# Softmax row factors to the layout of the outputs: through memory by DMA instead of through TensorE

**Profiler page.** One profiled execution on the slowest core, in us unless ns is written; L12 is line 12 of the kernel. 1 busy time (PEld: TensorE's weight loads), 2 busy tenths in 40 slices (PEclk: granted clock), 3 DMA queues, 4 the chain that ended last, 5 costly groups with the idle time before them and its releaser, 6 DMA issues.

```text
span 1038.3 us, 17308 instructions
## 1 busy us (share of the span) xinstructions
PE 968.9 (93%) x5660; PEld 820.0 (79%) x5660; DVE 476.9 (46%) x1282; ACT 437.4 (42%) x1114; POOL 152.6 (15%) x145
## 2 busy tenths in 40 slices
PE   7999999999988899999999999999969989899896
PEld 4787787878876688888888888889967878788775
DVE  5666666666666743221131131112165663655642
ACT  5666666666664323210111111111146565565562
POOL 5424324233230000000000000000042011020000
PEclk9999999999999899999999999999987999989997
DMA  8544453454300132400000000000000011111111
GB/s 197 140 111 114 114 124 85 112 123 104 94 19 21 39 114 92 102 1 1 1 1 1 0 1 1 1 1 1 1 23 23 11 37 41 28 33 39 42 46 45
DMA packets 90531, 54.10 MB, mean 52 GB/s; under 512 B 67280, under 2 KB 75472, under 8 KB 90480
## 3 DMA queue, kind: packets, MB, share of 16 engines
q1 hardware_dynamic: 89280, 53.13, 19.8%
q10 hardware_dynamic: 1200, 0.30, 0.1%
HBM read 34.46 MB, written 4.79 MB: 38 GB/s over the span
## 4 chain that ended last, share of the span: by engine, by line
PE 84%; DVE 5%; issue 5%; POOL 2%; ACT 2%; DMA 1%; SPq 0%; DVEq 0%; POOLq 0%; ACTq 0%
PE slot L760 10%; PE slot L762 10%; PE slot L761 10%; PE ptp L804 7%; PE ptp L760 7%; PE ptp L762 7%; PE ptp L761 7%; PE slot L784 5%; PE O L760 4%; PE O L761 4%; PE O L762 4%; PE slot L785 4%; PE slot L889 3%; PE slot L855 2%; POOL cut L631 1%
## 5 line engine op out<-in xcount | busy, mean ns | idle before, releaser
L1099 ACT ACTIVATE Pb<-biased,row_min 64x576 f32<-64x576 f32 (+4 forms) x240 | 145.1, 605 | 156.9 <-DVE row_min L1355 155.0
L1241 ACT ACTIVATE hhi<-ptp 128x512 fp32r<-128x512 f32 (+1 forms) x80 | 44.4, 555 | 326.3 <-PE ptp L762 326.3
L1537 DVE SCALAR_TENSOR_TENSOR hlo<-ptp,hhi 128x512 fp32r<-128x512 f32 (+1 forms) x80 | 51.0, 637 | 282.7 <-ACT hhi L1241 282.7
L804 PE MATMUL ptp<-identf,Pb 128*128 128x128 f32 (+1 forms) x720 | 115.7, 270 | 22.3 <-issue 19.5
L1355 DVE CUSTOM_DVE_ANT_0 biased<-slot,ncum 64x576 f32<-64x576 f32 (+4 forms) x160 | 86.5, 541 | 102.8 <-PE slot L788 85.5
L1366 DVE TENSOR_TENSOR PTlo<-ptp,PThi 128x320 fp32r<-128x320 f32 (+4 forms) x240 | 116.4, 486 | 11.4 <-ACT PThi L1112 10.1
L784 PE MATMUL slot<-QK 128*128 128x288 f32 (+4 forms) x288 | 103.2, 363 | 18.5 <-DVE QK L1405 9.9
L761 PE MATMUL ptp<-ulo,w1hi 128*128 128x512 f32 (+1 forms) x320 | 118.5, 370 | 0.0
L762 PE MATMUL ptp<-uhi,w1lo 128*128 128x512 f32 (+1 forms) x320 | 118.5, 370 | 0.0
L760 PE MATMUL ptp<-uhi,w1hi 128*128 128x512 f32 (+1 forms) x320 | 118.4, 370 | 0.0
L760 PE MATMUL slot<-hhi,w2hi 128*128 128x512 f32 (+1 forms) x320 | 117.9, 368 | 0.3 <-DVE hlo L1537 0.3
(11 more groups left out here) (163 smaller groups left out, 1782.9 us busy)
## 6 DMA issues: line engine op xcount, KB each, us to landing
KX<-QK SPq DMA_DIRECT2D x48, 288.0 KB, 4.0
ncum<-neg_cum SPq DMA_DIRECT2D x32, 288.0 KB, 3.7
qkn<-in_q SPq DMA_DIRECT2D x32, 128.0 KB, 2.8
vn<-in_v SPq DMA_DIRECT2D x32, 128.0 KB, 3.3
w1raw<-in_moe_w_ch SPq DMA_DIRECT2D x16, 256.0 KB, 2.8
w2raw<-in_moe_w_ch SPq DMA_DIRECT2D x16, 256.0 KB, 3.1
out<-osb SPq DMA_DIRECT2D x16, 256.0 KB, 2.0
qkn<-in_k SPq DMA_DIRECT2D x30, 128.0 KB, 2.5
```

The costliest lines, as they stand in the source:

```text
L804: last = pe.transpose(ptp[n % 2][:, j * w:(j + 1) * w], Pb[i][0:w, j * P:(j + 1) * P], identf[0:w, 0:w])
L1099: act.activation(Pb[i][0:w, 0:n], biased[0:w, m % 2, 0:n], ACT.Exp, bias=row_min[0:w, m % 10:m % 10 + 1], scale=-1.0, accum_out=row_sum[u] ...
L1241: act.activation(hhi[f % 2][:, 0:n], hidden_bank(c, f), ACT.Relu).then_inc(h_hi, 1)
L1537: dve.scalar_tensor_tensor(out=hlo[f % 2][:, 0:n], in0=hidden_bank(c, f), scalar=0.0, in1=hhi[f % 2][:, 0:n], op0=ALU.max, op1=ALU.subtrac ...
```

**Old kernel.**

| | before |
|---|---|
| time, median of 3 | 1048.7 us (1048.5 to 1051.76) |
| profiled execution: its own time, its span | 1041.02 us, 1038.3 us |
| PE busy | 968.9 us (93%) |
| DVE, ACT, POOL busy | 46%, 42%, 15% |
| chain that ended last | PE 84%, DVE 5%, issue 5%, POOL 2%, ACT 2%, DMA 1% |
| granted TensorE clock, mean | 0.968 |
| SyncE's DMA queue | 89280 packets, 53.13 MB, 19.8% of 16 engines' span |

**Computes.**

```python
def _attn_ref(q, k, v, s):                       # (4, 8, 576, 64)
    scores = scale * np.matmul(q, k.transpose(0, 1, 3, 2))
    cum = np.cumsum(np.maximum(s, 0.0), axis=-1)
    bias = -(cum[:, :, :, None] - cum[:, :, None, :])
    scores = np.where(causal, -1e9, scores + np.minimum(bias, 0.0))
    attn = np.exp(scores - np.max(scores, axis=-1, keepdims=True))
    attn = attn / (np.sum(attn, axis=-1, keepdims=True) + 1e-09)
    return np.matmul(attn, v)

def _moe_ref(x, U, V, w_ch1, w_ch2):             # x (4, 576, 512)
    u = x + (x.transpose(0, 2, 1) @ U @ V).transpose(0, 2, 1)
    return u + np.maximum(u @ w_ch1, 0.0) @ w_ch2

def _moe2_ref(x, w_gate, wq, wk, wv, wo):        # 4 experts, head size 64
    w = top2_softmax(x @ w_gate)
    for e in range(E):
        a = causal_softmax(scale * (x @ wq[e]) @ (x @ wk[e]).T)
        out += w[..., e] * (a @ (x @ wv[e]) @ wo[e])
    return out
```

**Patch.** The inverse sums are kept in an order of head and tile (two buffers), and two DMAs store them to a small tensor in memory, one row of 640 numbers per head. Once both have landed, two DMAs load each row on the 64 partitions of its head, which gives norm directly. The transpose, the split, the selection matmuls with their two banks of the ring, ScalarE's copy and the selection matrix go. The four DMAs stand in SyncE's queue between those that were there: the store ahead of the move of K, the load behind it.

```diff
-    inv = sb("inv", [P, P], F32)
-    invT = sb("invT", [64, P], F32R)
-    sel = sb("sel", [64, NT, P], F32R)
+    inv = [sb(f"inv{i}", [P, 2, NT], F32) for i in range(2)]
...
+            def store_factors(ph, u, pair):
+                sp.wait_ge(ph.inverted, at(1, 1, pair))
+                hold(sp)
+                for h in range(2):
+                    sp.dma_start(factors_dram[u, h].rearrange("(t p) -> p t", p=P), inv[u][:, h, :],
+                                 allow_slow_non_contiguous=True).then_inc(ph.inv_stored, 16)
+
+            def load_norm(ph, u, pair, first=False):
+                sp.wait_ge(ph.inv_stored, at(32, 32, pair))
+                if not first:
+                    sp.wait_ge(ph.o_done, at(0, 1, pair))
+                hold(sp)
+                for h in range(2):
+                    sp.dma_start(norm[h * D:(h + 1) * D, :], factors_dram[u, h:h + 1, 0:S].to_broadcast([D, S])).then_inc(ph.norm_in, 16)
...
                     if more:
                         load_qk(at(u + 2, 2, d), u, at(u + 1, 2, d))
+                    if exists(d, u - 1):
+                        store_factors(phA, 1 - u, at(u - 1, 2, d))
                     if more or u == 0:
                         exchange_k(phA, 1 - u, kind, d)
+                    if exists(d, u - 1):
+                        load_norm(phA, 1 - u, at(u - 1, 2, d), kind == "first")
+                    if more or u == 0:
                         load_ncum(at(u + 1, 2, d), 0, when_read(kind, ("S", u, 0, NT - 1), d))
...
             bodies(sp, phA, feed)
+            store_factors(phA, 1, 2 * BODIES_A - 1)
+            load_norm(phA, 1, 2 * BODIES_A - 1)
...
+                    elif x[0] == "S" and x[2:] == (0, LAG) and exists(d, x[1] - 1):
+                        store_factors(phC, 1 - x[1], at(x[1] - 1, 2, d))
+                    elif x[0] == "S" and x[2:] == (0, NT - 1) and exists(d, x[1] - 1):
+                        load_norm(phC, 1 - x[1], at(x[1] - 1, 2, d), kind == "first")
...
-            if (h, i) == (0, LAG) and exists(d, u - 1):
-                pe_factor_rows(pe, ph, at(u, 2, d))
             pe_transpose(pe, ph, d, 5 * g + i)
...
-        def pe_broadcast(pe, ph, c, d, count):
-            wait_slot_free(pe, ph, c, d)
-            pe.wait_ge(ph.invT_lo, count)
-            for lo in [0, P, 2 * P, HALF, 3 * P, 4 * P]:
-                ...
-                last = pe.matmul(slot_of(c)[:, lo // HALF, lo % HALF:lo % HALF + hi - lo], sel[:, j, :],
-                                 invT[:, lo - j * P:hi - j * P], start=lo % HALF == 0, stop=hi in (HALF, S))
...
-        def act_factor_rows(act, ph, count):
-            act.activation(invT[:, :], factor_rows[0:64, :], ACT.Copy).then_inc(ph.invT_hi, 1)
-        def act_broadcast(act, ph, c, d):
-            act.activation(two(norm[:, :]), slot_view(c), ACT.Copy).then_inc(ph.freed[c.bank], 1)
...
-                dve.reciprocal(inv[:, 0:2 * NT], sums[:, :])
-                dve.reciprocal(inv[:, 32:32 + 2 * NT], sums[:, :]).then_inc(ph.inverted, 1)
+                dve.reciprocal(by_head, sums[:, :].rearrange("p (t h) -> p t h", h=2)).then_inc(ph.inverted, 1)
...
-        def dve_factor_rows(dve, ph, count):
-            dve.tensor_tensor(invT[32:64, :], factor_rows[32:64, :], invT[32:64, :], ALU.subtract)\
-               .then_inc(ph.invT_lo, 1)
...
             dve.wait_ge(ph.pv_done, at(2 * pair + 2, 4, d))
-            wait_slot_read(dve, ph, *norm_at)
+            dve.wait_ge(ph.norm_in, at(32 * (pair + 1), 64, d))
```

More of the change, by code:

```diff
@@ L98, in attention_moe_experts_kernel @@
     neg_cum_dram: bass.AP,
+    factors_dram: bass.AP,
     out: bass.AP,
@@ L274, in attention_moe_experts_kernel @@
         burst_set = sem("burst_set")
-        consts, held, sel_made, v_zero = sem("consts"), sem("held"), sem("sel_made"), sem("v_zero")
+        consts, held, v_zero = sem("consts"), sem("held"), sem("v_zero")
         s_in, cum_step, cum_stored = sem("s_in"), sem("cum_step"), sem("cum_stored")
@@ L302, in attention_sems @@
             ph.inverted = sem(f"inverted{tag}")
-            ph.invT_hi = sem(f"invT_hi{tag}")
-            ph.invT_lo = sem(f"invT_lo{tag}")
+            ph.inv_stored = sem(f"inv_stored{tag}")
+            ph.norm_in = sem(f"norm_in{tag}")
             ph.o_done = sem(f"o_done{tag}")
@@ L315, in attention_moe_experts_kernel @@
         SCALE_STEP = 2
-        factor_rows = ptp[0][:, 384:512]
         phA, phC = attention_sems("A"), attention_sems("C")
@@ L329, in size @@
                 return 1 if ORDER[x[3]] < NT - 1 else 2
-            return 2 if x[0] == "RB" or x in (("V", 0), ("OUT", 0)) else 1
+            return 2 if x in (("V", 0), ("OUT", 0)) else 1
         SEQ_A = []
@@ L338, in attention_moe_experts_kernel @@
             a, b, n = score[2 * u], score[2 * u + 1], natural(1 - u)
-            SEQ_A += [a[0], n[0], a[1], n[1], a[2], n[2], a[3], n[3], a[4], ("RB", 1 - u)]
+            SEQ_A += [a[0], n[0], a[1], n[1], a[2], n[2], a[3], n[3], a[4]]
             SEQ_A += [b[0], n[4], b[1], n[5], b[2], b[3], b[4]]
@@ L343, in attention_moe_experts_kernel @@
         phA.plan, phA.per, phA.per_bank = lay_ring(
-            SEQ_A, size, natural(0), lambda x: x != ("RB", 1),
-            lambda x: x[0:2] != ("N", 0), [("RB", 1)], BODIES_A)
+            SEQ_A, size, natural(0), lambda x: True, lambda x: x[0:2] != ("N", 0), [], BODIES_A)
         a, b, c, d_ = score
@@ L351, in attention_moe_experts_kernel @@
         Q, K = ([[(what, u, half) for half in range(2)] for u in range(2)] for what in "QK")
-        SEQ_C = [a[0], K[1][0], a[1], K[1][1], a[2], Q[1][0], a[3], Q[1][1], a[4], ("RB", 1)] + b
-        SEQ_C += [V[0], c[0], OUT[0], V[1], c[1], V[2], c[2], OUT[1], c[3], OUT[2], c[4], ("RB", 0)]
+        SEQ_C = [a[0], K[1][0], a[1], K[1][1], a[2], Q[1][0], a[3], Q[1][1], a[4]] + b
+        SEQ_C += [V[0], c[0], OUT[0], V[1], c[1], V[2], c[2], OUT[1], c[3], OUT[2], c[4]]
         SEQ_C += [d_[0], V[3], OUT[3], d_[1], OUT[4], V[4], d_[2]] + K[0] + [d_[3]] + Q[0] + [d_[4]]
@@ L357, in attention_moe_experts_kernel @@
         phC.plan, phC.per, phC.per_bank = lay_ring(
-            SEQ_C, size, V + K[0] + Q[0], lambda x: x != ("RB", 1) and x[0] != "OUT",
-            lambda x: x[0] != "V" and not (x[0] in "QK" and x[1] == 0), [("RB", 1)] + OUT, B)
+            SEQ_C, size, V + K[0] + Q[0], lambda x: x[0] != "OUT",
+            lambda x: x[0] != "V" and not (x[0] in "QK" and x[1] == 0), OUT, B)
         gate_step, gate_in, gate_exped = sem("gate_step"), sem("gate_in"), sem("gate_exped")
@@ L593, in body_c @@
                         exchange_k(phC, x[1], kind, d)
+                    elif x[0] == "S" and x[2:] == (0, LAG) and exists(d, x[1] - 1):
+                        store_factors(phC, 1 - x[1], at(x[1] - 1, 2, d))
+                    elif x[0] == "S" and x[2:] == (0, NT - 1) and exists(d, x[1] - 1):
+                        load_norm(phC, 1 - x[1], at(x[1] - 1, 2, d), kind == "first")
             bodies(sp, phC, body_c)
-            for x, c in phC.plan["flush"][1:]:
+            store_factors(phC, 1, 2 * B - 1)
+            load_norm(phC, 1, 2 * B - 1)
+            for x, c in phC.plan["flush"]:
                 store(c, 0, x[1], B - 1)
@@ L639, in attention_constants @@
                     pool.memset(row_sum[u][:, :], 1.0)
-                    pool.memset(QK[u][:, 0:2, S:SP_].bitcast(F32), 0.0)
-                pool.memset(inv[:, :], 0.0).then_inc(consts, 1)
+                    last = pool.memset(QK[u][:, 0:2, S:SP_].bitcast(F32), 0.0)
+                last.then_inc(consts, 1)
                 if phase == 0:
@@ L646, in attention_constants @@
                     pool.memset(Vhi[u][:, :, :, :].bitcast(F32), 0.0).then_inc(v_zero, 1)
[L647 to L658, removed]
             pool.memset(identf[:, :], 0.0).then_inc(c_consts, 1)
@@ L684, in values_a @@
                     pool.tensor_tensor(dst[1], vn[u][:, :, :, :], dst[0], ALU.subtract).then_inc(phA.v_split, 1)
-                    if kind == "first" and u == 0:
-                        select_rows(0)
-                    elif kind != "last" or u == 0:
+                    if (kind, u) != ("first", 0) and (kind != "last" or u == 0):
                         cut_pair(kind, u, d)
@@ L839, in pe_after_scores @@
                     pe_pv(pe, ph, d, g - back, tiles)
-        def pe_factor_rows(pe, ph, count):
-            pe.wait_ge(ph.inverted, count)
-            return pe.transpose(factor_rows, inv[:, :], identf[:, :])
-        def pe_broadcast(pe, ph, c, d, count):
-            wait_slot_free(pe, ph, c, d)
-            pe.wait_ge(ph.invT_lo, count)
-            for lo in [0, P, 2 * P, HALF, 3 * P, 4 * P]:
-                j = lo // P
-                hi = min((j + 1) * P, HALF if lo < HALF else S)
-                last = pe.matmul(slot_of(c)[:, lo // HALF, lo % HALF:lo % HALF + hi - lo], sel[:, j, :],
-                                 invT[:, lo - j * P:hi - j * P], start=lo % HALF == 0, stop=hi in (HALF, S))
```

(54 more changed lines are left out.)

**After the run.** Run time went up by 11.4%.

The kernel takes 1169.7 us (median of 4 runs, 1166.85 to 1171.36) against 1049.95 us before (the three runs above and one more): a ratio of 1.1143, 95% interval 1.1104 to 1.1181, so 11.4% slower where 1.1% faster was forecast. The profiled execution took 1168.41 us, its span is 1166.6 us.

What follows compares the result with a forecast made beforehand. TensorE, busy 93% of the span, was taken to bound the kernel; minus 17 us for its shed work plus 6 us for the ends made 11 us faster: 1037 us, 1.1% faster, between 1022 and 1062 us.

Steps and rivals of the forecast that it cites:

- The gain of TensorE: Inside 22 pairs: TensorE sheds transposes and selection matmuls, 23 us in all, of which three quarters count: 17 us faster.
- The store: Inside each pair: the two stores of 640 single elements take 4.5 us.
- it just fits: Inverse to scaling in a pair: two DMA round trips take 9 to 10 us, 10.8 us are there.
- The strongest way to the other side: First 16 pairs: stores take 8 us or more, VectorE stands 3 us per scaling, TensorE lacks banks: about 1080 us.
- The ends: At the ends of the two attentions nothing hides the path: 4 us and about 2 us are lost.

**Why the prediction was wrong.**

The main cause of the 11.4%: the factors are stored as single 4-byte elements next to each other in memory, 16 of them to each 64 bytes, and such a store lands after 8.3 to 10.8 us (the pieces of the chain) where the median is 2.4 us once the elements are 64 bytes apart. With the elements 64 bytes apart, as many of them, and the load still waiting for the store, the kernel took 1037.1 us against 1169.7. The load read other rows of the same size there; with such a load and the store unchanged the kernel took 1163.47 us, even without the wait between them.

- **The gain of TensorE: right.** The prediction took 23 us of transposes and selection matmuls away and counted 17, for waits on the other engines would fill the rest. With the transfers left out altogether the kernel took 1024.57 us against 1047.22, 22.65 us less. Some 6.4 us of that are the two ends, which took 2.7 and 2.5 us from inverse to scaling in place of 5.1 and 6.5; the other 16 us are close to the 17. The profiled executions do not confirm this share by themselves: from the first inverse to the last in each attention they differ by only 8 us, at a clock of 0.99 before and 0.96 without the transfers in the first attention. With stores in runs of 20 bytes (the five factors of a partition in one piece) and the loads, the kernel took 1035.51 us against 1048.64, 13.1 us less. That this is close to the 11 us of the sum (17 less 6 for the ends) is in part luck, for the ends then cost nothing and the rest came out below 17.
- **The store: the step that failed.** "Two stores of 640 single elements I put at 4.5 us by the first of these", by a load in runs of 256 bytes that lands after 3.3 us, and so "it just fits". The store alone took 9.73 us in the pair at 204 us, the path from inverse to scaling 14.8 us, and only 10.8 were free. With runs of 20 bytes it landed after 1.9 us, and then the path did fit: no wait for norm was left but the ones at the two ends and 0.2 us.
- **The price of being late.** The strongest way to the other side was 8 us or more for the store, 3 us of standing at each of 16 scalings, 1080 us. The way was the right one, its price far too low. VectorE waited 117.8 us for norm, 81.5 us at 16 scalings of the first attention and 36.3 us at 5 of the second, which this way had left out. TensorE has no slack there. What stops it is not a lack of free banks, as the prediction had it, but that the next product may not write O before the scaling: of its idle time, 93.7 us are put down to 19 of these scalings.
- **The clock.** In the first attention TensorE stands for 3.6 to 6.2 us at each scaling but the last and then works below its full clock: 0.85 over the first attention (30 to 411 us) against 0.99 before (30 to 318 us). The run with 20-byte runs has the same 5492 matmuls, busy for 959.5 us; in the changed kernel they are busy for 982.0 us. Those 22.5 us were in no term of the prediction. With the 93.7 us and the two ends, 7.8 and 7.6 us longer than with 20-byte runs, they make up the 129.4 us between the spans of these two kernels to about 2 us.
- **The ends.** 4 us and 2 us were counted. From inverse to scaling the first end took 13.5 us in place of 5.1, the second 13.4 in place of 6.5. With 20-byte runs they took 5.7 and 5.8 us, so these too are the store's, and with a fast store the two together lose nothing.

What the number of elements would explain, it does not: half of the elements as single ones took 1170.67 us, all of them as single ones, 512 bytes apart, 1038.7 us. The Trainium skill (DMA: Bandwidth & Descriptors, Rules for kernel authors) says that a strided last dimension goes out as one descriptor for each element and is to be rearranged. The queue's packets agree (124608 with single elements, 100032 with 20-byte runs), and the advice was right here; but by the count alone the spread elements would have been as slow, and they were not.

Nor was it only the wait on the semaphore. With the load moved off the stored rows and that wait taken away, the kernel still took 1163.47 us: the load landed after 9.7 us in place of 3.4. The move of K behind the same store, which goes between partitions and not to memory, was held up too (9.4 us where 4.1 us were enough behind a fast store), so the memory that the load reads is not the whole reason. What holds them up was not tried; another queue for the store would tell whether it is the queue.

**What to carry to other kernels.**

Before a transfer through memory is put on a path with little slack, look at how its writes lie: single elements from many partitions side by side in memory can take 9 us for 5 KB, as runs or 64 bytes apart 2 to 2.5 us; here that decides between 1.2% faster and 11.4% slower. The faster forms are no finished kernels, though: with 20-byte runs the load brings the factors in an order that is not that of norm, with the spread elements it did not read them at all, and what a load that puts them in order costs was not measured. No row of another transfer priced this store, and a price taken from one needs a range that holds more than twice its value. TensorE could not go on here before the result was used, so nearly all of the delay was lost, and the lower clock after each wait came on top.

**What the runs showed of the hardware.**

- 4-byte writes to neighbouring addresses are slow in their completion, not in their packets: at the kernel's last store the packets were through after some 3 us, and 5.8 us passed with no traffic before the load was issued. 640 and 1280 elements took the same 8.1 to 10.9 us; a spacing of 64 or 512 bytes brought medians of 2.4 and 2.6 us, and runs of 20 bytes, some three to each 64 bytes, 1.9 us. That writes to one block of 64 bytes go one after the other would fit all this, but is an inference. The Trainium skill (DMA: Bandwidth & Descriptors, Anatomy of one DMA — SWDGE (gpsimd) path) says of DMAs that GpSimd issues that the semaphore can only come when the last byte is confirmed in the memory, and that this can be surprisingly long; these DMAs were issued by SyncE, and their 5.8 us agree with that.
- What was issued behind such a store in the same queue landed late: loads from memory (9.7 us for 3.4, 7.6 us for 3.6), and a move between partitions as well (9.4 us for 4.1).
- TensorE's granted clock was 0.57 on average in the 6.3 us in which it stood at the end, and 0.50, its lower level of 1.2 GHz, in the 3.7 us after that.
